# Second routing on raw dot products with the norm beside it, and six of 24 lane compares on ScalarE

**Profiler page.** The page is one execution under the profiler, slowest core; times in us unless marked ns, Lnnn a source line. Parts: engine busy times, 40 slices in busy tenths (PEclk is TensorE's granted clock), DMA queues, the critical chain, the costliest instruction groups (busy, mean ns, idle before and its releaser), DMA issues.

```text
span 779.0 us, 21188 instructions
## 1 busy us (share of the span) xinstructions
PE 742.0 (95%) x7381; PEld 649.8 (83%) x7388; DVE 435.1 (56%) x1256; ACT 315.3 (40%) x822; POOL 408.2 (52%) x559
## 2 busy tenths in 40 slices
PE   7999999899999997999999999699999999999997
PEld 3677788777887876999999999569999889899997
DVE  8798887766666664355676655833233432322322
ACT  4467567530000001476677766723333333332331
POOL 4586775700000004978878876534455754856442
PEclk8999999955555555999999999899999999999999
DMA  6576668544932202553654644364768779672220
GB/s 185 185 220 194 198 198 264 185 133 147 341 105 92 84 4 61 179 175 118 198 180 128 197 153 129 110 198 119 231 192 228 190 212 254 181 231 76 88 99 18
DMA packets 64451, 126.24 MB, mean 162 GB/s; under 512 B 14711, under 2 KB 46480, under 8 KB 63602
## 3 DMA queue, kind: packets, MB, share of 16 engines
q1 hardware_dynamic: 44770, 84.19, 34.9%
q0 software_dynamic: 7728, 29.92, 12.8%
q10 hardware_dynamic: 11872, 10.99, 5.2%
HBM read 93.58 MB, written 15.34 MB: 140 GB/s over the span
## 4 chain that ended last, share of the span: by engine, by line
PE 83%; DVE 7%; issue 4%; POOL 3%; ACT 2%; DMA 1%; POOLq 0%; SPq 0%; DVEq 0%; ACTq 0%
PE bank L1687 12%; PE bank L1688 11%; PE bank L1689 11%; PE bank L1645 5%; PE bank L1621 4%; PE bank L1845 4%; PE bank L1723 3%; PE bank L1726 3%; PE bank L1727 3%; PE bank L1450 3%; PE bank L1493 2%; PE bank L1523 2%; PE bank L1427 2%; PE bank L1821 2%; PE bank L1820 2%
## 5 line engine op out<-in xcount | busy, mean ns | idle before, releaser
L1687 PE MATMUL bank<-w_hi,hT_hi 128*128 (+1 forms) x440 | 140.8, 320 | 2.3 <-DVE hT_lo L1263 1.5
L1688 PE MATMUL bank<-w_lo,hT_hi 128*128 (+1 forms) x440 | 136.7, 311 | 0.0
L1689 PE MATMUL bank<-w_hi,hT_lo 128*128 (+1 forms) x440 | 136.4, 310 | 0.0
L861 POOL TENSOR_TENSOR w_lo<-w_raw,w_hi 128x320 fp32r<-128x320 f32 x128 | 109.0, 881 | 33.7 <-DMA w_hi<-w_raw 17.8
L832 POOL DMA_INDIRECT routing_arena<-x_rows,routing_arena x24 | 23.4, 976 | 152.6 <-DVE routing_arena L1251 143.5
L848 POOL TENSOR_TENSOR w_lo<-w_raw,w_hi 128x256 fp32r<-128x256 f32 x124 | 93.6, 787 | 3.7 <-ACT w_hi L608 3.0
L1687 PEld LDWEIGHTS bank<-w_hi,hT_hi 128*128 128x128 f32 x440 | 82.7, 188 | 4.5 <-DVE hT_lo L1263 2.6
L1688 PEld LDWEIGHTS bank<-w_lo,hT_hi 128*128 128x128 f32 x440 | 82.8, 188 | 0.0
L1689 PEld LDWEIGHTS bank<-w_hi,hT_lo 128*128 128x128 f32 x440 | 82.7, 188 | 0.0
L694 ACT ACTIVATE hT_hi<-bank 128x512 fp32r<-128x512 f32 x62 | 33.9, 596 | 96.7 <-PE bank L1845 96.5
L1263 DVE SCALAR_TENSOR_TENSOR hT_lo<-bank,hT_hi 128x384 fp32r<-128x384 f32 x64 | 35.7, 557 | 60.3 <-ACT hT_hi L615 60.3
(11 more groups left out here) (297 smaller groups left out, 1823.6 us busy)
## 6 DMA issues: line engine op xcount, KB each, us to landing
w_raw<-in_moe_w SPq DMA_DIRECT2D x16, 1280.0 KB, 6.8
w_raw<-in_moe_w SPq DMA_DIRECT2D x16, 1024.0 KB, 5.6
turn_arena<-in_moe_w2t SPq DMA_DIRECT2D x12, 768.0 KB, 5.4
w_raw<-in_moe_w SPq DMA_DIRECT2D x32, 256.0 KB, 6.7
w_hi<-w_raw POOLq DMA_DIRECT2D x6, 1280.0 KB, 6.3
w_hi<-w_raw POOLq DMA_DIRECT2D x12, 512.0 KB, 7.8
routing_arena<-x_sorted ACTq DMA_DIRECT2D x31, 160.0 KB, 2.5
mlstm_arena<-in_q SPq DMA_DIRECT2D x32, 120.0 KB
```

The source lines that it names most:

```text
L861: return nc.gpsimd.tensor_tensor(w2_part(w2_lo, n)[:, k, :], w2_raw[:, k, :], w2_part(w2_hi, n)[:, k, :], ALU.subtract)
L1687: T.matmul(dst, a_hi, b_hi, start=first, stop=False)
L1688: T.matmul(dst, a_hi, b_lo, start=False, stop=False)
L1689: return T.matmul(dst, a_lo, b_hi, start=False, stop=last)
```

**Old kernel.**

| what | value |
|---|---|
| median of 3 runs | 780.94 us (779.34 to 782.17) |
| the profiled execution, its own time | 780.78 us |
| its span | 779.0 us |
| TensorE matmuls, busy | 742.0 us, 95% |
| VectorE, busy | 435.1 us, 56% |
| ScalarE, busy | 315.3 us, 40% |
| GpSimd, busy | 408.2 us, 52% |
| mean granted TensorE clock | 0.893 of full speed |
| first transpose of the second experts (L1785) | starts at 510.43 us |

**Task.**

```python
def _moe2_ref(x, expert_emb, tau, w1, w2):
    xn = x / (np.linalg.norm(x, axis=-1, keepdims=True) + 1e-06)
    en = expert_emb / (np.linalg.norm(expert_emb, axis=-1, keepdims=True) + 1e-06)
    logits = xn @ en.T / tau
    expert_idx = np.argmax(logits, axis=1)
    logits_shift = logits - logits.max(-1, keepdims=True)
    probs = np.exp(logits_shift)
    probs /= probs.sum(-1, keepdims=True) + 1e-09
    gate_w = probs[np.arange(N), expert_idx]
    for e in range(E):
        mask = expert_idx == e
        h = np.maximum(x[mask] @ w1[e], 0.0)
        out[mask] = gate_w[mask, None] * (h @ w2[e])
```

**Change tried.** Of the 24 lane compares ScalarE takes those of columns 6, 7, 14, 15, 22 and 23, each as a square of the difference and then relu(1 - square). VectorE takes the other 18, and TensorE waits for both. The embeddings are scaled by the inverse temperature ahead of time. In the second routing the choice is taken from the raw dot products, which are ordered as the logits are. The steps of the inverse norm are issued between the steps of the choice; the second signal of `choose3` now comes with the scaled differences. `place3` works out the rows' places first and the weights after them, and gives its signal last.

```diff
+ACT_LANES = tuple(g for g in range(24) if g % 8 >= 6)
...
-                    nc.scalar.activation(raw3[:, b, :], bank[5 + b][:, DM:YW], ACT.Copy)
+                    copied = nc.scalar.activation(raw3[:, b, :], bank[5 + b][:, DM:YW], ACT.Copy)
+                    if b == BPE - 1:
+                        copied.then_inc(raw3_ready, 1)
...
             def exps3(r):
-                act.wait_ge(dve_chose3, 2 * r + 1)
+                act.wait_ge(dve_chose3, 2 * r + 2)
                 nc.scalar.activation(work3[:, :, :], work3[:, :, :], ACT.Exp).then_inc(act_route3, 1)
...
+            def lane_row(i):
+                act.wait_ge(lane_apart, i + 1)
+                row = nc.scalar.activation(lane_is[:, ACT_LANES[i], :], lane_is[:, ACT_LANES[i], :], ACT.Relu, bias=1.0, scale=-1.0)
+                if ACT_LANES[i] % (G // PIECES) == G // PIECES - 1:
+                    row.then_inc(lanes_act, 1)
...
+            for i, g in enumerate(ACT_LANES):
+                nc.scalar.activation(lane_is[:, g, :], iota_b[:, :], ACT.Square, bias=dest_f[:, 1, g:g + 1], scale=-1.0).then_inc(lane_apart, 1)
+                if i:
+                    lane_row(i - 1)
+            lane_row(len(ACT_LANES) - 1)
...
+                link(V.reciprocal(tau[:, :], tau[:, :]))
...
+                link(V.tensor_tensor(emb_n[:, 2:3], emb_n[:, 2:3], tau[0:E, :], ALU.mult))
...
             for g in range(G):
+                if g in ACT_LANES:
+                    continue
                 last = V.tensor_scalar(lane_is[:, g, :], iota_b[:, :], dest_f[:, 1, g:g + 1], None, ALU.is_equal)
-                if g % size == size - 1:
+                if g % size == size - 3:
                     last.then_inc(dve_made, 1)
...
             def choose3(r):
 
+                dve.wait_ge(raw3_ready, r + 1)
+                link(V.tensor_reduce(best3[:, :], raw3[:, :, :], AX.X, ALU.max))
+                link(V.tensor_tensor(tied3[:, :, :], raw3[:, :, :], by_row(best3[:, :]), ALU.is_equal))
+                ranked = mark(V.tensor_tensor(prw3[:, :, :], tied3[:, :, :], prio[:, :, 0:BPE].rearrange("p e b -> p b e"), ALU.mult))
+                below = mark(V.tensor_tensor(below3[:, :, :], raw3[:, :, :], by_row(best3[:, :]), ALU.subtract))
+                need(ranked)
+                first = mark(V.tensor_reduce(pm3[:, :], prw3[:, :, :], AX.X, ALU.max))
                 dve.wait_ge(act_route3, 2 * r + 1)
-                inverse_norm(norm[:, :], nrt[:, :], rn[:, :])
-                link(V.tensor_scalar(rn[:, :], rn[:, :], tau[:, 0:1], None, ALU.mult))
-                link(V.tensor_tensor(logit3[:, :, :], raw3[:, :, :], by_row(rn[:, :]), ALU.mult))
-                link(V.tensor_reduce(best3[:, :], logit3[:, :, :], AX.X, ALU.max))
-                link(V.tensor_tensor(work3[:, :, :], logit3[:, :, :], by_row(best3[:, :]), ALU.is_equal))
-                link(V.tensor_tensor(prw3[:, :, :], work3[:, :, :], prio[:, :, 0:BPE].rearrange("p e b -> p b e"), ALU.mult))
-                link(V.tensor_reduce(pm3[:, :], prw3[:, :, :], AX.X, ALU.max))
-                link(V.tensor_tensor(choice3[:, :, :], prw3[:, :, :], by_row(pm3[:, :]), ALU.is_equal))
-                V.tensor_tensor(work3[:, :, :], logit3[:, :, :], by_row(best3[:, :]), ALU.subtract).then_inc(dve_chose3, 1)
-
+                guarded = mark(V.tensor_scalar(rn[:, :], nrt[:, :], TINY, None, ALU.max))
+                need(first)
+                chose = mark(V.tensor_tensor(choice3[:, :, :], prw3[:, :, :], by_row(pm3[:, :]), ALU.is_equal))
+                need(guarded)
+                over = mark(V.reciprocal(rn[:, :], rn[:, :]))
+                need(chose)
                 V.tensor_copy(prev3[:, 1, :], choice3[:, 0, :])
-                link(V.tensor_tensor(prev3[:, 2, :], choice3[:, 0, :], choice3[:, 1, :], ALU.add))
+                two = mark(V.tensor_tensor(prev3[:, 2, :], choice3[:, 0, :], choice3[:, 1, :], ALU.add))
+                need(over)
+                times = mark(V.tensor_tensor(rn[:, :], rn[:, :], norm[:, :], ALU.mult))
+                need(two)
                 V.tensor_tensor(csum3[:, :], prev3[:, 2, :], choice3[:, 2, :], ALU.add).then_inc(dve_chose3, 1)
+                need(times)
+                link(V.tensor_tensor(rn[:, :], rn[:, :], nrt[:, :], ALU.add))
+                link(V.tensor_scalar(rn[:, :], rn[:, :], 0.5, 1e-6, ALU.mult, ALU.add))
+                link(V.reciprocal(rn[:, :], rn[:, :]))
+                need(below)
+                V.tensor_tensor(work3[:, :, :], below3[:, :, :], by_row(rn[:, :]), ALU.mult).then_inc(dve_chose3, 1)
 
             def place3(r):
 
-
-                dve.wait_ge(act_route3, 2 * r + 2)
-                link(V.tensor_reduce(sum3[:, :], work3[:, :, :], AX.X, ALU.add))
-                link(V.tensor_scalar(sum3[:, :], sum3[:, :], 1e-9, None, ALU.add))
-                V.reciprocal(tokens[:, ds(BPE * r, BPE), DM + 1], sum3[:, :])
                 dve.wait_ge(rank3_ready, r + 1)
                 at = BPE * 128
                 in_choice = bank[2][:, at:at + BPE * E].rearrange("p (b e) -> p b e", b=BPE)
                 link(V.tensor_tensor(rank3[:, :, :], in_choice, offset[:, :].unsqueeze(1).to_broadcast([128, BPE, E]), ALU.add))
-                link(V.tensor_tensor(rank3[:, :, :], rank3[:, :, :], choice3[:, :, :], ALU.mult))
+                placed = mark(V.tensor_tensor(rank3[:, :, :], rank3[:, :, :], choice3[:, :, :], ALU.mult))
                 V.tensor_tensor(offset[:, :], offset[:, :], bank[2][:, at + BPE * E:at + (BPE + 1) * E], ALU.add)
+                need(placed)
                 with nc.allow_low_precision("row numbers are whole"):
-                    V.tensor_reduce(dest[:, ds(BPE * r, BPE)], rank3[:, :, :], AX.X, ALU.add).then_inc(route3_done, 1)
+                    V.tensor_reduce(dest[:, ds(BPE * r, BPE)], rank3[:, :, :], AX.X, ALU.add)
+                dve.wait_ge(act_route3, 2 * r + 2)
+                link(V.tensor_reduce(sum3[:, :], work3[:, :, :], AX.X, ALU.add))
+                link(V.tensor_scalar(sum3[:, :], sum3[:, :], 1e-9, None, ALU.add))
+                V.reciprocal(tokens[:, ds(BPE * r, BPE), DM + 1], sum3[:, :]).then_inc(route3_done, 1)
...
+                if g in ACT_LANES and g - 1 not in ACT_LANES:
+                    pe.wait_ge(lanes_act, g // (G // PIECES) + 1)
...
-                pe.wait_ge(dve_chose3, 2 * r + 2)
+                pe.wait_ge(dve_chose3, 2 * r + 1)
```

More of the change, by code:

```diff
@@ L293, in build @@
         raw3 = carve(128, [BPE, E])
-        logit3 = carve(128, [BPE, E])
+        tied3, below3 = carve(128, [BPE, E]), carve(128, [BPE, E])
         work3 = carve(128, [BPE, E])
@@ L337, in build @@
         ld_const = sem("ld_const")
+        lane_apart, lanes_act = sem("lane_apart"), sem("lanes_act")
         ld_gate, ld_head = sem("ld_gate"), sem("ld_head")
@@ L375, in build @@
         sq3_ready = sem("sq3_ready")
-        dve_chose3, act_route3, rank3_ready, route3_done = sem("dve_chose3"), sem("act_route3"), sem("rank3_ready"), sem("route3_done")
+        raw3_ready, dve_chose3, act_route3, rank3_ready, route3_done = sem("raw3_ready"), sem("dve_chose3"), sem("act_route3"), sem("rank3_ready"), sem("route3_done")
         front_pads, ids_done = sem("front_pads"), sem("ids_done")
@@ L1317, in experts1 @@
                 step3(0, 0)
-                base, per = chain.n, 2 * 18
+                base, per = chain.n, 2 * 17
                 with dve.Fori(0, E // 2 - 1) as j:
@@ L1372, in _ @@
             V.tensor_copy(offset[:, :], region[:, :])
-            link(V.reciprocal(tau[:, :], tau[:, :]))
             dve.wait_ge(x_stored, 32)
```

**Estimate beforehand.** TensorE, busy for 95% of the span, was taken as the bound, with gains only where it stands still for routing: 1.0 (sort) + 1.4 (last routing) = 2.4 us, 780.9 - 2.4 = 778.5 us, range 776.2 to 780.9.

**Effect.** The edit hardly moved the run time (-0.33%).

| | before | changed |
|---|---|---|
| median of 22 runs each | 781.15 us (779.26 to 783.76) | 778.73 us (776.49 to 780.87) |
| span of the profiled execution | 779.0 us | 777.0 us |
| VectorE, busy | 435.1 us | 411.6 us |
| ScalarE, busy | 315.3 us | 319.0 us |
| mean granted TensorE clock | 0.893 | 0.894 |

The changed kernel takes 0.9967 of the time before, with a 95% interval of 0.9957 to 0.9977. That is 2.6 us less (1.8 to 3.4).

The account below looks back on a forecast made before the run.

Parts of the forecast that it names:

- The sort, forecast 1.0 us: Sort by lane ahead of the first transposes: 18 compares take 2.93 us, 0.98 us less, and the whole 1.0 us comes through.
- ScalarE's six rows fit beside VectorE's 18: In the sort, ScalarE's twelve small activations for six rows were taken to fit beside VectorE's 2.93 us.
- The last routing, forecast 1.4 us: Ahead of the second experts: the maximum skips the norm; GpSimd's next scatter comes at 501.24 in place of 502.68, gaining 1.4 us.
- The end of VectorE's last routing: Ahead of the second experts, the last routing signal was to come near 500.0 in place of 501.9 us.
- GpSimd's earlier scatters were taken as fixed: Scatters of the routing before end at 500.94 us; the next follows after 0.3 us at the earliest, at 501.24.
- Inside the expert loop the change brings nothing: In the expert loop routing hides behind matmuls, so one VectorE operation less changes nothing.
- The fillers are no floor: Ahead of the second experts, filler matmuls of 7.89 us start with the signal and end before the rows land.
- the way named for the other side: Later transfers or the restart clock take both gains back, ScalarE's rows end a microsecond late: 782.0 us; slower had chance 0.07.

**Why the prediction came out right, and where two of its steps were off.**

Points in time are counted here from the end of the last product of the first experts.

**The main cause.** The changed kernel took 778.73 us where the kernel before took 781.15 us; the ratio is 0.9967 (0.9957 to 0.9977), 2.6 us less. Two places where TensorE stands still for routing got shorter: the sort ahead of the first experts by 0.98 us, and the last routing ahead of the second experts by 2.0 us. With only the six compares moved to ScalarE the kernel took 781.10 us beside 781.72 us for the kernel before, 0.8 us less by the ratio; with only the second routing changed it took 779.36 us beside 781.72 us, 1.9 us less. The forecast was 778.5 us, with 1.0 us from the sort and 1.4 us from the last routing.

**The sort, forecast 1.0 us: right.** VectorE's 18 compares end 2.94 us behind their start where 24 took 3.91 us, and the sort takes 5.46 to 5.48 us where it took 6.45 us, in each profile with six rows on ScalarE. The gather takes 3.6 to 3.7 us behind it in each, so nothing is given back there.

**ScalarE's six rows fit beside VectorE's 18: right, with nothing to spare.** Its last activation ends at 295.05 us from the start of the span and VectorE's last compare at 295.02 us. With nine rows on ScalarE the sort took 6.78 us, and the kernel 780.89 us where the changed one had 778.75 us.

**The last routing, forecast 1.4 us: the mechanism was right, the term too small by 0.6 us.** The argument was that the choice no longer waits for the norm and that GpSimd, busy with the scatters of the step before, would then hold the last scatters up. It measured 2.0 us: the first scatter moved from 6.54 to 4.46 us behind the last product, and the first transpose from 14.29 to 12.30 us. The end of VectorE's last routing was forecast well, about 1.9 us earlier; it came 2.1 us earlier, at 3.69 in place of 5.77 us. The step that failed is that GpSimd's earlier scatters were taken as fixed. They moved by 0.8 us themselves, from 1.28 to 0.47 us. With the new order in the last routing alone, and the old one inside the expert loop, they stayed at 1.27 us, the last step's first scatter came at 5.09 us, right behind them, and the gain at that point was 1.45 us, which is what was forecast. Once GpSimd is free early, VectorE's order matters too: with the weights worked out ahead of the places again the first scatter started at 5.08 us. Each of the two alone costs 0.6 us at the same point, and the two don't add.

**Inside the expert loop the change brings nothing: this was wrong.** TensorE indeed doesn't wait for routing there: from 310 us to the last product it waits 1.5 us in all in both kernels, and for the first layer's results. But VectorE's lag at the end of the loop did reach the path. In the kernel before, VectorE's routing chain for the step before the last ran beside eight subtractions of GpSimd, and steps of 0.18 us took 0.4 to 0.76 us; the chain ended only 2 us ahead of the last product. This held ScalarE up, so that its 1.28 us table load delayed the copy of the last dot products to 0.34 us behind the last product, and it held up the places of that step and so GpSimd's scatters. With GpSimd's subtractions held back until the chain was done, the same steps took 0.16 to 0.23 us and the copy came at 0.04 us; the kernel was no faster (782.02 us beside 781.84 us), because GpSimd was then late itself. The changed kernel starts its choice without waiting for the square root, 9.9 us ahead of the last product's end, and most of its chain is done when the subtractions begin. The Trainium skill, "SBUF — State Buffer", section "Who interferes with whom", says that a VectorE instruction with two SBUF inputs contends with a GpSimd instruction that reads SBUF, that one in a mode with two ports contends with GpSimd, and that a reduction never does. The trace agrees: beside the subtractions operations on two inputs took 0.41 to 0.69 us, operations with a scalar 0.45 and 0.60 us and a copy 0.76 us, while the two reductions and the reciprocal between them stayed at 0.18 us.

**The fillers are no floor: right.** These are matmuls without a result that TensorE runs between the last routing and the second experts, to stay busy. They end 0.84 us ahead of the transposes in the changed kernel. With 14 in place of 27 the transposes came at 12.21 us in place of 12.30 us, but the clock fell to 1.2 GHz just there and the kernel took 780.46 us beside 778.75 us. In the kernel before they end only 0.17 us ahead of the transposes; these start 5.22 us behind the last scatter, no later than in kernels whose fillers ended 1.6 us earlier than their transposes (5.34 and 5.35 us).

**The sum.** The two stretches give 2.97 us in the profiles, while the times say 2.6 us with an interval of 1.8 to 3.4 us. That later transfers would take the gain back, the way named for the other side, was not seen in the whole: over twelve profiles the second experts took 269.44 us in the mean with the old last routing and 269.57 us with the new one, each with a scatter of over 1 us. In one profile it happened on a small scale: with the old order in the last routing alone the first scatter came 0.4 us earlier than in the kernel before, and the transposes 0.3 us later. The forecast of 778.5 us was right within 0.3 us although its routing term was 0.6 us too small; so close a match is in part luck, as the times resolve the gain only to 0.8 us. The sum also had no term for the stretch of the first experts. That stretch is by 0.3 us longer in the mean with six rows on ScalarE, 195.24 us over seven profiles, than with all rows on VectorE, 194.92 us over three. It follows the moment at which the clock rises, and whether that moment depends on the change or scatters is open: the ranges, 194.78 to 195.67 and 194.87 to 195.01 us, overlap.

**What to carry to other kernels.**

An engine that never makes the bottleneck wait inside a loop can still be late at the loop's end, and then its lag stands on the path: look at the last turn of the loop by itself, and at what the engines that take over there are still doing. When a chain is shortened up to the next engine's queue, ask whether the work ahead in that queue hangs on the same chain; here it did, and the gain was 2.0 in place of 1.4 us. Before moving work to a second engine take its price for a piece from the trace, not the first engine's: at 0.49 against 0.163 us a row, six of 24 rows balance and nine lose all of the sort's gain.

**What the runs showed of the hardware that was not expected.**

The clock's late return cost more than the change of the sort brought. In the kernel before TensorE's granted clock was at 1.2 GHz from the first routing on, 155 us from the start of the span. TensorE was busy with matmuls of 8 columns for whole microseconds there (1.00 of the microsecond from 297 us). The clock rose only 7.5 us behind the first transposes, with pauses of 0.3 to 0.7 us between the groups of transposes. Over the profiles the stretch of the first experts goes with this time: 194.87 us where the clock rose 7.1 us behind the first transposes, 195.36 us at 8.3 us, 195.67 us at 9.0 us, 195.87 us at 9.6 us. With four more fillers, two ahead of the transposes and two between their groups, it rose 1.5 us behind them and the stretch was 193.55 us, 1.8 and 2.1 us shorter than in the two profiles of the changed kernel.

VectorE's instructions on 3 to 24 elements a row take 0.14 to 0.18 us each where GpSimd's work doesn't stretch them, and start 0.20 to 0.22 us apart where each needs the one before; of two chains laid into each other some start 0.05 to 0.12 us apart. Interleaving the norm with the choice is therefore nearly free: in the last routing the choice, from its maximum to the end of its last sum, takes 1.69 us with steps of the norm between its own, and took 1.63 us without them.
